# Order of the score and value matmuls of two heads: from alternating between the heads to one head after the other

## The diff under test

The scores of a unit are computed for h = 0 and then for h = 1, where before they alternated tile by tile. The wait for the exponentials of h = 1 of the unit before comes only ahead of the scores of h = 1, and the transposes of the probabilities of h = 0 come between the two heads' scores. The values are also computed head by head, each head waiting only for its own transposed probabilities, and in the strided units in another order of output halves. The work itself and its number of instructions are the same.

```diff
--- before.py
+++ after.py
@@ -1047,31 +1047,28 @@
                                        qkraw[g % 2][:, n, (4 * half + t) * P:(4 * half + t + 1) * P], ident[0:SP_ROWS, 0:SP_ROWS])
                 ins.then_inc(qk_transposed, 1)
 
-            def scores(U):
+            def scores(U, h):
                 g, c, half = U // 2, (U // 2) % PAIRS, U % 2
                 rows, tiles, w = unit_shape(U)
-                pe.wait_ge(qT_act, g + 1)
-                pe.wait_ge(qT_dve, g + 1)
-                pe.wait_ge(kT_ready, 2 * g + 2)
+                if h == 0:
+                    pe.wait_ge(qT_act, g + 1)
+                    pe.wait_ge(qT_dve, g + 1)
+                    pe.wait_ge(kT_ready, 2 * g + 2)
+                if U:
+                    pe.wait_ge(exp_ready, 2 * (U - 1) + h + 1)
                 m = mask_l[:, half, :, :] if c < LOCAL_PAIRS else spread(mask_s[:, :], 1, 4)
-                for h in range(2):
-                    if U:
-                        pe.wait_ge(exp_ready, 2 * (U - 1) + h + 1)
-                    pe.matmul(by(psS[h][0:rows], w, tiles * w), identb[0:rows, 0:rows], m, start=True, stop=False)
+                pe.matmul(by(psS[h][0:rows], w, tiles * w), identb[0:rows, 0:rows], m, start=True, stop=False)
                 for t in range(tiles):
-                    for h in range(2):
-                        if c < LOCAL_PAIRS:
-                            key = query = (half * tiles + t) * rows
-                        else:
-                            head, step, _ = strided_tile(half, h, t)
-                            query = (head * SP_T + step) // 2 * rows
-                            key = STRIDE + query
-                        ins = pe.matmul(psS[h][0:rows, t * w:(t + 1) * w],
-                                        qT[g % 2][h * DH:(h + 1) * DH, query:query + rows],
-                                        kT[g % 2][h * DH:(h + 1) * DH, key:key + w],
-                                        start=False, stop=(t == tiles - 1))
-                        if t == tiles - 1:
-                            ins.then_inc(scores_ready, 1)
+                    if c < LOCAL_PAIRS:
+                        key = query = (half * tiles + t) * rows
+                    else:
+                        head, step, _ = strided_tile(half, h, t)
+                        query = (head * SP_T + step) // 2 * rows
+                        key = STRIDE + query
+                    ins = pe.matmul(psS[h][0:rows, t * w:(t + 1) * w],
+                                    qT[g % 2][h * DH:(h + 1) * DH, query:query + rows],
+                                    kT[g % 2][h * DH:(h + 1) * DH, key:key + w], start=False, stop=(t == tiles - 1))
+                ins.then_inc(scores_ready, 1)
 
             def transpose_probs(U, h):
                 rows, tiles, w = unit_shape(U)
@@ -1092,19 +1089,15 @@
 
                     n_v = sum(6 if j % PAIRS < LOCAL_PAIRS else 2 for j in range(g % 2, g + 1, 2))
                     pe.wait_ge(v_in[g % 2], 16 * n_v)
-                pe.wait_ge(pT_act, U + 1)
-                pe.wait_ge(pT_dve, U + 1)
-                if c < LOCAL_PAIRS:
+                for h in range(2):
+                    pe.wait_ge((pT_act, pT_dve)[h], U + 1)
                     for t in range(tiles):
-                        for h in range(2):
-                            ins = pe.matmul(psO[h * DH:(h + 1) * DH, t * rows:(t + 1) * rows],
-                                            vloc[g % 2][:, h, half * tiles + t, :],
-                                            pT[0:w, h, t * rows:(t + 1) * rows], start=True, stop=True)
-                else:
-                    for h, t in ((0, 0), (1, 2), (0, 1), (1, 3), (1, 0), (0, 2), (1, 1), (0, 3)):
-                        head, step, to = strided_tile(half, h, t)
-                        ins = pe.matmul(psO[head * DH:(head + 1) * DH, to * rows:(to + 1) * rows],
-                                        vstr[g % 2][:, head, step, :],
+                        if c < LOCAL_PAIRS:
+                            head, to, vv = h, t, vloc[g % 2][:, h, half * tiles + t, :]
+                        else:
+                            head, step, to = strided_tile(half, h, t)
+                            vv = vstr[g % 2][:, head, step, :]
+                        ins = pe.matmul(psO[head * DH:(head + 1) * DH, to * rows:(to + 1) * rows], vv,
                                         pT[0:w, h, t * rows:(t + 1) * rows], start=True, stop=True)
                 ins.then_inc(heads_done, 1)
 
@@ -1202,10 +1195,10 @@
                 g = U // 2
                 if U == 2 * LOCAL_PAIRS:
                     pe.wait_ge(mask_s_ready, 1)
-                scores(U)
-                if U:
-                    transpose_probs(U - 1, 0)
-                    transpose_probs(U - 1, 1)
+                for h in range(2):
+                    scores(U, h)
+                    if U:
+                        transpose_probs(U - 1, h)
                 if g + 1 < ALLPAIRS:
 
                     transpose_half(g + 1, U % 2, 0)
```

## The computation

```python
def _attn_ref(q, k, v):                      # 2 batches, 8 heads, 576 positions, 64 wide
    scores = scale * np.matmul(q, k.transpose(0, 1, 3, 2))
    mask_local = (rel >= 0) & (rel < stride)                              # stride 32
    mask_strided = (rel >= 0) & (pos[None, :] % stride == pos[:, None] % stride)
    scores = np.where(masks, scores, -1000000000.0)
    attn = np.exp(scores - np.max(scores, axis=-1, keepdims=True))
    attn = attn / (np.sum(attn, axis=-1, keepdims=True) + 1e-09)
    return np.matmul(attn, v)

def reference(...):
    x = attention.transpose(0, 2, 1, 3).reshape(B * S, H * D)             # 1152 x 512
    x = _moe_ref(x, ...)                     # sum over e of P[:, e] * relu(x @ w1[e]) @ w2[e]
    return _moe2_ref(x, ...)                 # each row: its top 2 of 8 experts
```

## The kernel as it stood

| | us |
|---|---|
| median of three runs | 1200.73 |
| lowest and highest | 1196.27, 1200.97 |
| the profiled execution | 1196.27 |
| its span | 1194.5 |
| busy in the span: TensorE matmuls | 1165.6 (98%) |
| busy: TensorE weight loads | 1039.3 (87%) |
| busy: VectorE | 487.0 (41%) |
| busy: ScalarE | 325.7 (27%) |
| busy: GpSimd | 106.6 (9%) |

### One profiled run, no edit

One profiled execution on the slowest core, in us unless ns is written; L12 is line 12 of the kernel. 1 busy time (PEld: TensorE's weight loads), 2 busy tenths in 40 slices (PEclk: granted clock), 3 DMA queues, 4 the chain that ended last, 5 costly groups with the idle time before them and its releaser, 6 DMA issues.

```text
span 1194.5 us, 19152 instructions
## 1 busy us (share of the span) xinstructions
PE 1165.6 (98%) x6697; PEld 1039.3 (87%) x6697; DVE 487.0 (41%) x1003; ACT 325.7 (27%) x710; POOL 106.6 (9%) x118
## 2 busy tenths in 40 slices
PE   7989999999999999999999999999998999999997
PEld 4677999999999999999999999999897889888885
DVE  4656624213323312512331331241136566665663
ACT  4773113112212211310211221130131344343332
POOL 3222000000000000000000000000001222222222
PEclk9699999999999999999999999999997999999999
DMA  7643203002201300400220120040003666556653
GB/s 168 149 138 114 75 1 123 19 0 70 70 0 45 95 0 0 130 11 0 70 70 0 60 81 0 0 141 27 27 18 97 188 186 178 160 153 168 168 150 78
DMA packets 82338, 96.42 MB, mean 81 GB/s; under 512 B 22177, under 2 KB 56993, under 8 KB 82305
## 3 DMA queue, kind: packets, MB, share of 16 engines
q1 hardware_dynamic: 76400, 81.23, 22.5%
q0 software_dynamic: 5904, 14.75, 5.9%
HBM read 85.05 MB, written 10.91 MB: 80 GB/s over the span
## 4 chain that ended last, share of the span: by engine, by line
PE 95%; DVE 1%; issue 1%; ACT 1%; DMA 1%; SPq 1%; POOLq 0%; POOL 0%; DVEq 0%; ACTq 0%
PE bank L1137 15%; PE bank L1151 15%; PE bank L1153 15%; PE bank L1152 15%; PE bank L1139 15%; PE bank L1138 15%; PE bank L1069 1%; PE bank L1358 1%; PE bank L1280 1%; PE bank L1082 1%; PE bank L1106 1%; PE bank L1060 1%; PE bank L1343 1%; ACT prs L570 0%; PE bank L1185 0%
## 5 line engine op out<-in xcount | busy, mean ns | idle before, releaser
L1151 PE MATMUL bank<-w2hi,hhi 128*128 128x512 f32 (+1 forms) x768 | 300.9, 392 | 0.0
L1153 PE MATMUL bank<-w2hi,hlo 128*128 128x512 f32 (+1 forms) x768 | 299.8, 390 | 0.0
L1152 PE MATMUL bank<-w2lo,hhi 128*128 128x512 f32 (+1 forms) x768 | 299.7, 390 | 0.0
L1137 PE MATMUL bank<-xhi,w1hi 128*128 (+1 forms) x768 | 258.6, 337 | 0.0
L647 ACT ACTIVATE hhi<-bank 128x384 fp32r<-128x384 f32 x184 | 90.6, 492 | 611.7 <-PE bank L1139 611.7
L1139 PE MATMUL bank<-xhi,w1lo 128*128 (+1 forms) x768 | 257.3, 335 | 0.0
L1138 PE MATMUL bank<-xlo,w1hi 128*128 (+1 forms) x768 | 257.3, 335 | 0.0
L745 DVE SCALAR_TENSOR_TENSOR hlo<-bank,hhi 128x384 fp32r<-128x384 f32 (+1 forms) x256 | 139.0, 543 | 267.2 <-ACT hhi L647 234.3
L1153 PEld LDWEIGHTS bank<-w2hi,hlo 128*128 128x128 f32 (+1 forms) x768 | 141.6, 184 | 33.1
L1152 PEld LDWEIGHTS bank<-w2lo,hhi 128*128 128x128 f32 (+1 forms) x768 | 141.7, 185 | 31.0
L1151 PEld LDWEIGHTS bank<-w2hi,hhi 128*128 128x128 f32 (+1 forms) x768 | 141.7, 185 | 30.8
(11 more groups left out here) (176 smaller groups left out, 853.4 us busy)
## 6 DMA issues: line engine op xcount, KB each, us to landing
w1raw<-in_moe_w_dram SPq DMA_DIRECT2D x68, 512.0 KB, 4.7
w2raw<-in_moe_w_dram SPq DMA_DIRECT2D x68, 512.0 KB, 4.2
qkraw<-in_q_dram SPq DMA_DIRECT2D x16, 144.0 KB
qkraw<-in_k_dram SPq DMA_DIRECT2D x16, 144.0 KB
out_dram<-ysb POOLq DMA_DIRECT2D x3, 768.0 KB, 6.9
x1rows<-acc SPq DMA_DIRECT2D x9, 256.0 KB, 2.0
vloc<-in_v_dram SPq DMA_DIRECT2D x8, 144.0 KB
vstr<-in_v_dram SPq DMA_DIRECT2D x8, 144.0 KB
```

The source lines that it names most:

```text
L1137: pe.matmul(bank[:, 0:n], wh, xh(c), start=(c == 0), stop=False)
L1151: pe.matmul(psY[tt][0:rows, :], hh, w2hi[:, f, :], start=(f == 0), stop=False)
L1152: pe.matmul(psY[tt][0:rows, :], hh, w2lo[:, f, :], start=False, stop=False)
L1153: ins = pe.matmul(psY[tt][0:rows, :], hl, w2hi[:, f, :], start=False, stop=(f == FC - 1))
```

## Timing with the edit

Change in run time: +0.62%.

The changed kernel took 1206.02 us (median of 20 runs, 1193.36 to 1226.87), and the kernel before, in runs beside it, 1195.66 us (20 runs, 1189.41 to 1204.24). The ratio is 1.0062, 95% interval 1.0037 to 1.0089: slower by some 7 us, clear of zero and small. Ten of the changed kernel's 37 runs with a clock on record, those at a mean granted clock of 0.970 or less, took 1214.79 to 1227.14 us and are left out of that ratio; over all 37 the mean is 1209.0 us. (The mean granted clock is TensorE's clock averaged over one execution, as a share of 2.4 GHz.) The profiled execution of the changed kernel took 1205.9 us, span 1204.1.

The account below looks back on a forecast made before the run. Only attention, the first 105 us, could move: ScalarE nearly full early, TensorE full later. Costs of 2.4 and 3 us less 1.6 us back gave +3.8 us on 1200.73, so 1204.5 us, between 1194 and 1213.

Parts of the forecast that it names:

- The removed alternation: Attention scores: sixteen instructions would go from about 0.70 to 1.05 us without overlap between the halves, 0.35 more a unit.
- The values: Value matmuls in attention would lose part of their overlap between the halves, an estimated 0.2 us more a unit.
- Units 10 to 15: Six units filled by layer 1: later second scores and maximum, less 0.2 us back, cost 0.4 us each, 2.4 in all.
- The stretch at half the clock: Three attention units with TensorE always busy: the 0.5 us of added TensorE work a unit doubles, 3 us in all.
- The early units: ScalarE nearly full; first scores no longer wait for the second head's exponentials: 0.2 us back for each of eight, 1.6 us.
- The second maximum coming later: In the six fill units, second scores end about 0.6 us later, and the second maximum (0.82 us for two) with them.
- The other side: Earlier start and denser TensorE hold the clock from 41 to 60 us, saving 5 to 7 us: about 1194 us; faster 0.17.

Follow-up runs that it names:

- the scores' part alone: The changed kernel with the values of the kernel before, alternating and behind both copies; scores head by head, transposes between them: 1214.64 us, ratio 1.0137.
- the same-row run: The kernel before, order unchanged, with only the score matmuls of h = 1 reading partitions 0 to 63 like h = 0: 1214.91 us, ratio 1.0145.

## Looking back

### Why the prediction was right, and where its terms were off

The forecast was 1204.5 us, slightly slower, with 46% on no change (within 2%) and 37% on slower; measured were 1206.02 us and a ratio of 1.0062, a small loss. The direction and the mechanism, lost overlap against shorter waits, were right. That the time came within 1.5 us is luck: the forecast added 3.8 us to a median of three runs, 1200.73, while the kernel before took 1195.66 in the 20 runs beside the changed one, and the loss by the ratio is 7.4 us, about twice the forecast. The main cause of the outcome is that the score matmuls of one head in a row all use the same 64 rows of the array and no longer overlap. With the order left as it was and only the second head's scores moved to the first head's rows, the 16 score instructions of a strided unit went from 0.68 to 1.18 us, the unit at the full clock from 5.65 to 6.07, and the kernel took 1214.91 us instead of 1197.42; at about the same mean clock, 8.7 us more. The Trainium skill ("TensorE: Matmul & The Clock Gate", Part 3, The mechanism) says that a weight load overlaps a matmul in flight only when the row group differs; the trace agrees for the scores, 74 ns an instruction on the same rows against 43 on alternating ones, though it doesn't show the weight loads' share apart.

- The removed alternation, put at 0.35 us a unit: right in kind, too small. The price was taken from transposes, 66 ns each; on the same rows in the old order the scores cost 0.50 us more in a strided and 0.65 us in a local unit (1.48 against 0.83), and head by head 0.65 and 0.8, about twice the old time. At half the clock it was 1.5 us in a local unit.
- The values, put at 0.2 us more a unit: 0.36 in a local unit (1.01 us against 0.65, start to start) and 0.2 in a strided one. With the values' order changed alone a strided unit at the full clock was 0.25 us shorter (5.40 against 5.65) and the kernel took 0.9977 of the time before (0.9941 to 1.0013): the longer matmuls start in what was the wait for VectorE's copy. Over the whole kernel that gain is not to be told from none.
- Units 10 to 15, put at 0.4 us each, 2.4 in all: 0.41 us in a strided unit (6.06 against 5.65), 0.66 in a local one (6.73 against 6.07), but 5.1 us in all six between the traces, 2.0 of it in unit 14, where the clock was at half in the trace of after and not in that of before. The 0.4 also came about otherwise than forecast: TensorE's own work in the strided unit grew by 1.0 us, not 0.5, and the whole wait of 0.59 us before the values went.
- The stretch at half the clock, put at 3 us for three units: mis-sized too. One local unit there went from 5.98 to 7.70 us, and from unit 7 to unit 10 the difference between the traces moved by 4.7 us; the clock also came back later, 0.71 from 60 to 75 us where it was 0.85.
- The early units, put at 1.6 us back (0.2 for each of eight, from the first head's earlier start): nothing came back. Where both traces have the full clock, units 2 to 5 took 18.83 us instead of 17.52. TensorE's idle time fell from 3.4 us to 1.1 there, but its busy time rose by 3.6. The changed kernel was 2.2 us ahead at unit 7 all the same, since the trace of before had a wait of 1.6 us for a load and a spell at half the clock before unit 2, and its long stretch at half the clock began 4 us sooner.
- The second maximum coming later, taken as what carries the cost in units 10 to 15: the smaller part. With both heads' scores ahead of the transposes, so that the second maximum came sooner, a strided unit was 0.25 us shorter (6.07 against 6.32, the values alternating in both), while the kernel was no faster (1217.86 us against 1214.64). In the changed kernel no wait is left before the values of that unit; TensorE's own time is the cost, and the shorter waits (12.9 us to 3.8 between 12 and 105 us) are what paid part of it back.
- The other side, denser TensorE that holds the clock: it did not come. The changed kernel's clock held to about 45 us instead of 41 in the two traces, but over many runs it was lower (0.976 mean of 37 runs, 0.980 and 0.985 in 17 and 11 runs of before, not all beside them), and in the trace with the lost overlap alone it stood at 0.70 from 12 to 30 us and at 0.50 from there to about 80.

What the change costs depends on the clock. At a mean clock of 0.991 the changed kernel took 1193.3 to 1195.0 us and the kernel before 1189.0 to 1189.8, about 4 to 5 us; at 0.976 the difference is 9 us (about 1208.1 against 1198.7 to 1199.1), and further down about 10 (1214.8 at 0.970 against 1204.5 at 0.969).

Why the scores' part alone (1214.64 us) and the same-row run (1214.91) measured worse than the whole (1206.02) is settled only so far. The values are not the reason: same-row scores took 1214.91 us with alternating values and 1214.93 with values head by head. At an equal clock scores alone and the whole change agree: 1208.61 and about 1208.1 us at 0.976, 1214.8 to 1215.0 at 0.971 and 1214.8 at 0.970. So the difference lies in the clock that the runs had. Which order gets which clock, and why, was not found; none of the 24 runs that lost the scores' overlap without being the whole change had more than 0.977, where the kernel before reached 0.992 and the whole change 0.991.

### What to carry to other kernels

Matmuls that contract over only 64 rows should alternate between the halves of the array, as they did here, each half with its own output bank; ordering them by head so that a consumer can start sooner doubled their time here and was worth less than it cost, even though TensorE's waits between 12 and 105 us fell by 70%. Count a removed wait only against the busy time that is added to the same engine. Where the clock switches between runs, compare runs at the same mean granted clock as well as medians, and single units at the full clock: 0.25 us a unit shows there and not in the medians.

### What the runs showed of the hardware

The time follows the mean granted clock of the run closely. The changed kernel took 1193.3 us at 0.991, 1208.1 at 0.976 and 1226.6 to 1227.1 at 0.957, about 10 us for each 0.01; the kernel before took 1189.4 at 0.991 and 1204.5 at 0.969, about 7 for each 0.01. That spread of 34 us within one kernel is over four times the effect that was sought. The lower of its two levels (0.50, 1.2 GHz) came in stretches inside attention, though TensorE was busy there for 14.6 to 15.0 of 15 us, and the long stretch set in at different times: 41 us in the trace of before, about 45 after, about 20 to 22 in four of the others. With the values' order changed alone there was none so long: it stood at 0.50 from 30 to 36 us, from 57 to about 60 and from 95 to 98.

Overlap between the halves also held for value matmuls that write the two halves of one bank's partitions: 12 local instructions took 0.65 us alternating and 1.01 head by head. These matmuls use the same rows of the array and differ only in which half of the output partitions they write, so here an overlap goes with the output halves as well as with the rows. Two in a row on each half, as in the strided units, kept more of it (0.65 against 0.87).
